# Boundary between attention and experts: expert 1's high parts on ScalarE, the last pair's columns one by one, fewer list operations, and LayerNorm's g folded into w_ch1

### What does this kernel compute?

```python
scores = q @ k.T / sqrt(64)                       # per batch and head
thresh = max(scores, -1) - tau
scores = where(scores >= thresh, scores, -1e9)
attn = softmax(scores) @ v                        # -> x: 4 x 576 x 512
logits = x @ w_gate ; local = sigmoid(x @ w_local)
for b, s in order:                                # expert of a token
    fresh = argmax(logits[b, s])
    e = fresh if s == 0 or local[b, s] < 0.5 else previous e
    out[b, s] = softmax(logits[b, s])[e] * (relu(x[b, s] @ w1[e]) @ w2[e])
xn = (out - mean) / sqrt(var + 1e-6) * g_ln
result = out + relu(xn @ w_ch1) @ w_ch2
```

### Which lines change?

Expert 1's high parts are copied on ScalarE behind the last normalisation; GpSimd subtracts both halves behind its first nine gathers. The last pair's columns are transposed, copied and multiplied in three groups, into banks of scores. The exponent's subtraction moves behind the code. The lanes of the tokens are compared in four operations of five columns each, and the row number is multiplied into the other factor. g is loaded as columns, and GpSimd multiplies w_ch1's raw weights by it ahead of their split; the product of the rows with g is gone.

```diff
 # SyncE
-            sp.dma_start(g_row[:, :], g_ln.unsqueeze(0).broadcast_to([P, D])).then_inc(s_small, 16)
+            sp.dma_start(g_col[:, :], g_ln.rearrange("(c p) -> p c", p=P)).then_inc(s_small, 16)
 # GpSimd
-            pool.wait_ge(s_norm, HP * NT)
-            split_half(1, 1, 0)
             pool.wait_ge(s_xst[0], 16 * HP)
             pool.wait_ge(s_xst[1], 16 * HP)
             pool.wait_ge(s_from, 1)
             for t in range(2 + RING):
                 gather_rows(t)
-            split_half(1, 1, 1)
+            for half in range(2):
+                c = slice(half * HS, (half + 1) * HS)
+                pool.wait_ge(w_hi1, half + 1)
+                pool.tensor_tensor(w_hl[:, 1, 1, c], w_raw[:, c], w_hl[:, 1, 0, c].bitcast(F32),
+                                   ALU.subtract).then_inc(w_sp[half], 1)
             for t in range(2 + RING, MT):
                 gather_rows(t)
...
+            pool.wait_ge(s_small, 48)
+            for half in range(2):
+                pool.wait_ge(w_in[half], E * 16 + 16)
+                for c in range(KC // 2):
+                    rows = slice(half * HS + c * FC, half * HS + (c + 1) * FC)
+                    pool.tensor_tensor(w_raw[:, rows], w_raw[:, rows],
+                                       g_col[:, half * 2 + c:half * 2 + c + 1].broadcast_to([P, FC]), ALU.mult
+                                       ).then_inc(w_gain, 1)
+            pool.wait_ge(w_gain, KC)
             split_later(E, 0)
...
-                for j in range(TB):
-                    t = b * TB + j
-                    pool.wait_ge(c_xn, t + 1)
-                    pool.tensor_tensor(xn[:, t % 2, :], xn[:, t % 2, :], g_row[:, :], ALU.mult).then_inc(c_xg, 1)
 # TensorE: LAST = [[0, 1], [2], [3]]
+            def last_columns(group):
+                par = (HP - 1) % 2
+                pe.wait_ge(s_norm, (HP - 1) * NT + MIX + 2 + LAST[group][-1])
+                for at, j in enumerate(LAST[group]):
+                    mm = pe.transpose(last_bank[group][:, at * P:(at + 1) * P], x_pair[:, par, j, :], ident[:, :])
+                if group == 0:
+                    mm = pe.matmul(last_bank[0][:, 2 * P:2 * P + TAIL], x_pair[:, par, NJ - 1, :], ident[:, 0:TAIL],
+                                   start=True, stop=True)
+                mm.then_inc(s_lastx, 1)
+            def last_logits(group):
+                pe.wait_ge(s_lastt, group + 1)
+                if group == 0:
+                    pe.wait_ge(s_lg, HP)
+                for j in LAST[group] + ([NJ - 1] if group == 0 else []):
+                    mm = pe.matmul(gate_part[:, j, :], xTr[:, j * P:(j + 1) * P], wg[:, bass.ds((HP - 1) % PPB, 1), :],
+                                   start=True, stop=True)
+                if group == len(LAST) - 1:
+                    mm.then_inc(s_gl, 1)
+            def last_step(hp, par):
+                transpose_tile(*back(hp, 0, par, 1))
+                pv_tile(*back(hp, 0, par, 2))
+                last_columns(0)
+                pv_tile(*back(hp, 1, par, 2))
+                last_logits(0)
+                last_columns(1)
+                last_logits(1)
+                last_columns(2)
+                last_logits(2)
...
-                pe.wait_ge(s_where, t + 2)
+                pe.wait_ge(s_where, t // NJ + 2)
                 mm = pe.matmul(pvo[:, 0:MT], in_lane[:, t, :], in_tile[:, t, :], start=(t == 0), stop=(t == TT - 1))
 # ScalarE
-            act.wait_ge(s_ex0, 1)
-            act.activation(ex[:, :, :], ex[:, :, :], ACT.Exp).then_inc(s_ex, 1)
+            act.wait_ge(s_norm, HP * NT)
+            for half in range(2):
+                c = slice(half * HS, (half + 1) * HS)
+                act.wait_ge(w_in[half], 32)
+                act.copy(w_hl[:, 1, 0, c], w_raw[:, c]).then_inc(w_hi1, 1)
+                if half == 0:
+                    act.wait_ge(s_ex0, 1)
+                    act.activation(ex[:, :, :], ex[:, :, :], ACT.Exp).then_inc(s_ex, 1)
 # VectorE
+            def last_taken(group):
+                dve.wait_ge(s_lastx, group + 1)
+                if group == 0:
+                    dve.tensor_copy(xTr[:, BODY:BODY + TAIL], last_bank[0][:, 2 * P:2 * P + TAIL])
+                js = LAST[group]
+                dve.tensor_copy(xTr[:, js[0] * P:(js[-1] + 1) * P], last_bank[group][:, 0:len(js) * P]).then_inc(s_lastt, 1)
...
             link(dve.tensor_reduce(mx[:, :], lg[:, :, 0:E], AX.X, ALU.max))
-            dve.tensor_tensor(ex[:, :, :], lg[:, :, 0:E], wide(mx[:, :]), ALU.subtract).then_inc(s_ex0, 1)
             link(dve.tensor_tensor(t8[:, :, :], lg[:, :, 0:E], wide(mx[:, :]), ALU.is_ge))
...
             dve.tensor_tensor(code[:, :], code[:, :], fresh[:, :], ALU.mult).then_inc(s_code, 1)
+            dve.tensor_tensor(ex[:, :, :], lg[:, :, 0:E], wide(mx[:, :]), ALU.subtract).then_inc(s_ex0, 1)
...
-            for t in range(TT):
-                dve.tensor_scalar(in_lane[:, t, :], lane[:, :], to_lane[:, t:t + 1], row_id[:, t:t + 1],
-                                  ALU.is_equal, ALU.mult).then_inc(s_where, 1)
+            dve.tensor_tensor(in_tile[:, :, :], in_tile[:, :, :], row_id[:, :].unsqueeze(2).broadcast_to([P, TT, MT]),
+                              ALU.mult).then_inc(s_where, 1)
+            for b in range(B):
+                ts = slice(b * NJ, (b + 1) * NJ)
+                dve.tensor_tensor(in_lane[:, ts, :], lane[:, :].unsqueeze(1).broadcast_to([P, NJ, P]),
+                                  to_lane[:, ts].unsqueeze(2).broadcast_to([P, NJ, P]), ALU.is_equal).then_inc(s_where, 1)
```

More of the change, by code:

```diff
@@ L88, in build @@
         neg_tau = sb(keep, "neg_tau", [P, 1])
-        g_row = sb(keep, "g_row", [P, D])
+        g_col = sb(keep, "g_col", [P, KC])
         eps_var = sb(keep, "eps_var", [P, 1])
@@ L227, in build @@
         s_gl = sem("s_gl")
+        s_lastx = sem("s_lastx")
+        s_lastt = sem("s_lastt")
         s_lg = sem("s_lg")
@@ L249, in build @@
         w_step = sem("w_step")
+        w_gain = sem("w_gain")
+        w_hi1 = sem("w_hi1")
         w_sp = [sem("w_sp0"), sem("w_sp1")]
@@ L271, in build @@
         c_xn = sem("c_xn")
-        c_xg = sem("c_xg")
         c_tp = sem("c_tp")
@@ L333, in blocks @@
             body(NB - 1, (NB - 1) % 2, False)
+        LAST = [[0, 1], [2], [3]]
+        last_bank = [scores[:, 0, 0, :], scores[:, 0, 1, :], scores[:, 1, 0, :]]
         gate_part = bankx[:, 0:NJ * (E + 1)].rearrange("p (j e) -> p j e", e=E + 1)
@@ L533, in split_half @@
                                    ALU.mult).then_inc(w_step, 1)
-                pool.wait_ge(w_step, FIRST_STEPS + s * 2 + half - 1)
+                pool.wait_ge(w_step, FIRST_STEPS + s * 2 + half - 3)
                 pool.tensor_tensor(w_hl[:, slot, 1, c], w_raw[:, c], w_hl[:, slot, 0, c].bitcast(F32),
@@ L681, in _ @@
             pe.wait_ge(s_small, 48)
+            def last_columns(group):
[26 more added lines that the diff above has]
+                last_logits(2)
             def step(hp, par, has_tiles, has_prev, has_prep):
+                if not has_tiles:
+                    return last_step(hp, par)
                 for i in range(NT):
@@ L845, in transposed_at @@
                 t = b * TB + j
-                pe.wait_ge(c_xg, t + 1)
+                pe.wait_ge(c_xn, t + 1)
                 ge(pe, c_xth, t - 1)
@@ L944, in step @@
                             high(hp + 1, use, 1 - par, bankx, 0)
-                    if has_prev and i == SLOT["tails"]:
+                    if has_prev and has_tiles and i == SLOT["tails"]:
                         take_tail(hp - 1)
@@ L1102, in _ @@
                 low(0, use, 0, first_bank[use])
+            def last_taken(group):
[4 more added lines that the diff above has]
+                dve.tensor_copy(xTr[:, js[0] * P:(js[-1] + 1) * P], last_bank[group][:, 0:len(js) * P]).then_inc(s_lastt, 1)
             def step(hp, par, has_tiles, has_prev, has_prep):
+                if not has_tiles:
+                    for group in range(len(LAST)):
+                        last_taken(group)
+                    return add_logits(hp - 1)
                 for i in range(NT):
@@ L1202, in _ @@
             link(dve.scalar_tensor_tensor(to_lane[:, :], to_tile[:, :], -float(P), best[:, :], ALU.mult, ALU.add))
-            dve.tensor_tensor(in_tile[:, :, :], to_tile[:, :].unsqueeze(2).broadcast_to([P, TT, MT]),
-                              tile_no[:, :].unsqueeze(1).broadcast_to([P, TT, MT]), ALU.is_equal).then_inc(s_where, 1)
-            for t in range(TT):
-                dve.tensor_scalar(in_lane[:, t, :], lane[:, :], to_lane[:, t:t + 1], row_id[:, t:t + 1],
-                                  ALU.is_equal, ALU.mult).then_inc(s_where, 1)
+            link(dve.tensor_tensor(in_tile[:, :, :], to_tile[:, :].unsqueeze(2).broadcast_to([P, TT, MT]),
+                                   tile_no[:, :].unsqueeze(1).broadcast_to([P, TT, MT]), ALU.is_equal))
```

(2 more changed lines are left out.)

### Where does the old version spend its time?

One profiled execution on the slowest core, in us unless ns is written; L12 is line 12 of the kernel. 1 busy time (PEld: TensorE's weight loads), 2 busy tenths in 40 slices (PEclk: granted clock), 3 DMA queues, 4 the chain that ended last, 5 costly groups with the idle time before them and its releaser, 6 DMA issues.

```text
span 1210.5 us, 20538 instructions
## 1 busy us (share of the span) xinstructions
PE 1124.7 (93%) x6836; PEld 1011.3 (84%) x6837; DVE 531.3 (44%) x1163; ACT 409.5 (34%) x820; POOL 392.3 (32%) x329
## 2 busy tenths in 40 slices
PE   4999999999999728999999899679999999999998
PEld 3999999999999717888888788479898989899897
DVE  5777777777777562222222222272130313222120
ACT  3777777677777401111111111231020201111010
POOL 1222222200000338299999994111010101001000
PEclk9999999999999858999999999879999999999999
DMA  8222222223224017955554544100100001010000
GB/s 233 53 60 49 68 69 59 49 57 78 60 49 167 22 16 207 339 180 178 183 171 156 170 153 164 62 18 9 44 1 26 27 18 35 9 43 7 19 1 26
DMA packets 109761, 100.92 MB, mean 83 GB/s; under 512 B 69344, under 2 KB 78560, under 8 KB 109216
## 3 DMA queue, kind: packets, MB, share of 16 engines
q1 hardware_dynamic: 98176, 76.32, 20.9%
q0 software_dynamic: 3440, 11.27, 3.3%
q10 hardware_dynamic: 8112, 12.88, 3.1%
HBM read 73.70 MB, written 22.04 MB: 79 GB/s over the span
## 4 chain that ended last, share of the span: by engine, by line
PE 81%; issue 5%; POOL 4%; DVE 3%; ACT 3%; DMA 1%; POOLq 0%; DVEq 0%
PE pvo L636 12%; PE scores L818 6%; PE scores L820 6%; PE scores L819 6%; PE ptr L623 5%; PE scores L613 3%; PE scores L748 3%; PE scores L750 3%; PE scores L749 3%; PE scores L614 3%; POOL w_hl L532 3%; PE pvo L748 3%; PE bankx L750 3%; PE bankx L748 3%; PE pvo L750 3%
## 5 line engine op out<-in xcount | busy, mean ns | idle before, releaser
L636 PE MATMUL pvo<-v_raw,pT 128*128 128x64 f32 (+1 forms) x1440 | 183.6, 275 | 8.8 <-ACT x_pair L894 8.1
L636 PEld LDWEIGHTS pvo<-v_raw,pT 128*128 128x128 f32 x1440 | 171.8, 192 | 22.0 <-issue 19.4
L1061 DVE SCALAR_TENSOR_TENSOR p_sb<-scores,thr,e_sb 128x576 f32<-128x576 f32 x144 | 117.7, 818 | 74.9 <-ACT e_sb L869 72.6
L535 POOL TENSOR_TENSOR w_hl<-w_raw,w_hl 128x4096 fp32r<-128x4096 f32 x16 | 144.1, 9003 | 1.3
L1020 ACT ACTIVATE hTc<-scores 128x384 fp32r<-128x384 f32 x96 | 47.2, 492 | 263.1 <-PE scores L820 263.1
L472 POOL TENSOR_TENSOR thr<-neg_tau,negm 128x1 f32<-128x1 f32 x144 | 27.3, 190 | 333.6 <-DVE negm L1052 333.6
L818 PE MATMUL scores<-xnT,w_hl 128*128 128x384 f32 x384 | 129.3, 337 | 1.5 <-DVE xnT L1291 1.5
L819 PE MATMUL scores<-xnT,w_hl 128*128 128x384 f32 x384 | 129.1, 336 | 0.0
L820 PE MATMUL scores<-xnT,w_hl 128*128 128x384 f32 x384 | 129.1, 336 | 0.0
L869 ACT ACTIVATE e_sb<-scores,negm 128x576 f32<-128x576 f32 x144 | 106.8, 742 | 57.6 <-DVE negm L1052 55.0
L532 POOL TENSOR_TENSOR w_hl<-w_raw,one 128x4096 fp32r<-128x4096 f32 x16 | 112.3, 7022 | 25.2 <-DMA w_raw<-in_moe_w 18.7
(11 more groups left out here) (191 smaller groups left out, 2043.0 us busy)
## 6 DMA issues: line engine op xcount, KB each, us to landing
w_raw<-in_moe_w SPq DMA_DIRECT2D x16, 2048.0 KB, 8.6
w_raw<-in_moe_w_ch SPq DMA_DIRECT2D x4, 2048.0 KB, 8.4
y_sorted<-y_sb ACTq DMA_DIRECT2D x25, 256.0 KB, 2.1
x_sorted<-ring SPq DMA_DIRECT2D x23, 256.0 KB, 4.5
xg<-x_sorted ACTq DMA_DIRECT2D x23, 256.0 KB, 2.9
q1T<-q1T SPq DMA_DIRECT2D x32, 144.0 KB, 2.4
out<-xm SPq DMA_DIRECT2D x18, 256.0 KB, 2.0
q_raw<-in_q SPq DMA_DIRECT2D x32, 128.0 KB, 2.4
```

The source lines that it names most:

```text
L535: pool.tensor_tensor(w_hl[:, slot, 1, c], w_raw[:, c], w_hl[:, slot, 0, c].bitcast(F32), ALU.subtract).then_inc(w_sp[half], 1)
L636: mm = pe.matmul(pvo[:, 0:width], pT[:, (par + i) % 2, c, :], v_raw[:, par, c, heads, :].rearrange("p h d -> p (h d)"), start=(c == 0), st ...
L1061: dve.scalar_tensor_tensor(p_sb[:, i % 3, 0:S].rearrange("p (a c) -> p a c", **two), scores[:, (par + i) % 2, :, 0:HALF], thr[:, m:m + 1], ...
```

### How fast was the old version?

| what | us |
|---|---|
| median time of the runs | 1211.18 |
| the profiled execution's own time | 1212.28 |
| its span | 1210.5 |
| TensorE matmul busy in the span | 1124.7 (93%) |
| VectorE, ScalarE, GpSimd busy | 531.3, 409.5, 392.3 |
| 413 to 455, the boundary: TensorE busy of 42 us | 10.56 |
| end of the last pair's normalisation, start of its last logits' sum | 413.5, 418.2 |
| the list of source rows is written; the first gather is issued | 445.6, 446.7 |
| first product of expert 0 starts | 457.4 |
| 470 to 775, the experts: TensorE busy of 305 us | 299.19 |
| 775 to 800, experts to last network: TensorE busy of 25 us | 8.06 |
| first product of the last network starts | 797.1 |
| GpSimd's last split ends, its first gather for the last network | 740.9, 779.9 |

### What was expected?

TensorE was taken to bound nearly the whole kernel, waiting at the boundary of attention and experts for VectorE's list operations, which GpSimd stretches. Sum: 9.7 + 2.8 - 0.7 = 11.8 us, so 1199.4 us, range 1196 to 1203.5.

### What happened to the run time?

The kernel now needs 1.5% less time.

The changed kernel takes 1193.12 us, the median of 4 runs (1192.66 to 1194.82), against 1211.24 us for the kernel before it, a ratio of 0.9853 with a 95% interval of 0.9836 to 0.9870. That is 18.1 us, where 11.8 us had been forecast; 1193.12 lies under the range of 1196 to 1203.5.

The account below looks back on a forecast made before the run.

Parts of the forecast that it names:

- GpSimd holds the list operations up, 8.6 us and 1.9 us: Boundary of attention and experts: without GpSimd's split beside them, the 160-element comparison returns 8.6 us, the subtraction before it 1.9.
- The load of g in 512 pieces costs 0.7 us at the start: Kernel start: loading g in 512 small pieces ahead of the first queries' copy costs 0.7 us.
- The second subtraction delays the experts by 2 us: Ahead of the remaining gathers: GpSimd subtracts twice, 9.0 us instead of 7.0 for one half; TensorE's later wait grows 2 us.
- The columns one by one save 1.5 us: From the last normalisation to the last logits' sum: taking the last columns singly saves 1.5 of 4.7 us.
- Lists change nothing: VectorE's list operations at the boundary: four long operations for twenty short ones change nothing.
- the subtraction's return costs 0.3 us: Boundary: of the 1.9 us returned for the subtraction, about 0.3 us comes back behind the code.
- LayerNorm gives 2.8 us: First LayerNorm block: dropping GpSimd's 1.27 us product with g, which slowed a 0.16 us operation to 1.83, gains 2.8 us.
- an estimate of 14: GpSimd's product of the weights with g: an estimated 14 us in two passes, fitting in its 39 idle us.

### Why was the prediction too small in its sum?

The forecast was 11.8 us faster; 18.1 us were measured. The main cause of the gain is that VectorE's list operations no longer run beside GpSimd's split of expert 1: with that split alone given back to GpSimd the kernel took 1204.88 us and lost 10.3 of the 18.1 us. In its trace two list operations of 0.32 us took 4.26 and 8.85 us, each to the end of a GpSimd pass, and the first gather came 12.3 us later.

- *GpSimd holds the list operations up, 8.6 us and 1.9 us.* Right, in kind and size: from the last logits' sum to the code it took 12.87 us before and 2.46 us after, 10.4 us less, against 10.5 forecast. The Trainium skill, on the page "SBUF — State Buffer", section "Who interferes with whom", says that a VectorE instruction with both inputs in SBUF contends with a GpSimd instruction that reads SBUF, while a reduction never does. The traces agree with that rule: beside the same GpSimd pass the reduction took 0.32 us, and the operation with two inputs behind it 4.26 us. The same section of the Trainium skill lists ports for ScalarE that no other engine shares. The trace agrees: a copy of 3.61 us on ScalarE left a comparison of 0.32 us beside it as it was.
- *The load of g in 512 pieces costs 0.7 us at the start.* This is the step that failed most. The term counted the new transfer, by a figure that no row gave, and put the one that it replaced at nothing. With no load of g ahead of the first queries' copy the first scores started 0.56 us earlier, at 15.81 us, so the pieces cost 0.56 us, all of it their place in the order of issues. With the 256 KB broadcast put back in their place the first scores started at 19.04 us instead of 16.37; the kernel took 1195.63 us, 1.9 us slower, which the runs alone could not tell from none. In the sum the start stood at -0.7 and was +2.3: 3.0 of the 6.3 us that the sum lacked. The trace of the kernel before held a sign of it: the first scores waited 9.8 us for a copy that stood in the same queue behind that broadcast and two small loads, and landed in 4.5 us.
- *The second subtraction delays the experts by 2 us.* Behind the first nine gathers GpSimd now subtracts twice (17.9 us) where it made one high part and subtracted once (16.0 us). The path was right: with one subtraction more on GpSimd there, 9.0 us, the kernel took 1203.42 us, 9.3 us more. The 2 us also reach the issue of the last gather (2.0 us later behind the first gather, in the mean) and of expert 2's load (1.8 us). What becomes of them behind that was wrong: only 0.9 us arrive on average at the split of expert 2, in a stretch of gathers, stores and loads that itself varies by 1.6 us with the same code. The experts' end shows nothing of them within a scatter of 2.2 us. The term was mis-sized by 1 to 2 us; why the load came sooner behind its issue stays open.
- *The columns one by one save 1.5 us.* The step between the traces is 2.2 us, and 1.75 us with the old way put back alone; too small by 0.3 to 0.7 us.
- *Lists change nothing, and the subtraction's return costs 0.3 us.* From the code to the first gather it became 0.56 us shorter (15.63 to 15.07). The stretch from the first comparison of tiles to the list of rows took 5.44 us before and 4.74 after.
- *LayerNorm gives 2.8 us, as the rows are no longer multiplied by g.* It gave 3.3 us, and 3.3 us were lost in the trace again with the product put back on the rows (1197.34 us, 3.5 us by the runs). The weights' product took 14.33 us of GpSimd (7.17 and 7.16) against an estimate of 14, and its split still ended at 741.3 us, 22.5 us before GpSimd's next work.

The terms now read 2.3 + 2.2 + 10.4 + 0.6 at the boundary, about 0 in the experts and 3.3 in LayerNorm: 18.8 us. The runs give 18.1, the one profiled execution 19.6.

### What carries over to other kernels?

A long two-input operation on GpSimd is not off the critical path because GpSimd is: look for short VectorE operations with two SBUF inputs beside it, and read whether they end when it ends. Where a small chain decides, give the long work to an engine that does not disturb it, or start it behind the chain (here both were done together, and neither was run alone), and then ask what the delayed work holds up in turn. When a change replaces a load, cost both: what the old one held up in its queue can be worth more than the new one's pieces: 3.2 us against 0.56 us here.

### What did the runs show of the hardware?

A 256 KB broadcast load took 3.6 to 4.0 us to land, and the transfers issued behind it on the same queue 4.4 to 4.8 us, against 2.0 to 2.6 us behind a load of 512 pieces with 2 KB in all; that such a small row, spread over 128 partitions, costs the start 3.2 us against no load there (19.04 to 15.81) was not expected. The 512 pieces cost the copies behind them nothing but 0.56 us of later issue. And a stretch with transfers on its path varies more than a single trace tells: from the issue of the first gather to the first product of the experts it took 10.07 us in the changed kernel, 10.94 with g on the rows and 11.95 with g's load moved, with the same instructions on that stretch.
